# Strassen sums accumulated in three PSUM banks per unit, with the two units of a cycle interleaved

### Which function is being tuned?

```python
# attention: 4 batches, 8 heads, 576 rows, head dimension 64; its output is x, 2304 tokens x 512
def _moe_ref(x, w_gate, w_val, w_out, rms_g):      # w_gate, w_val: 512 x 1536, w_out: 1536 x 512
    rms = np.sqrt(np.mean(x * x, axis=-1, keepdims=True) + 1e-06)
    xn = x / rms * rms_g
    g = xn @ w_gate
    silu = g * (1.0 / (1.0 + np.exp(-g)))
    val = xn @ w_val
    return (silu * val @ w_out).astype(np.float32)
def _moe2_ref(x, w_in, w_out):                     # w_in: 512 x 2048, w_out: 2048 x 512
    h = x @ w_in
    g = h * (1.0 / (1.0 + np.exp(-h)))
    return (g @ w_out).astype(np.float32)
```

### What was edited?

The products of a unit are accumulated by TensorE. M1, M6, M7 and M4 go one after the other into one bank, M2 has a bank to itself, and M3 is added onto M5 in a third. ScalarE copies the first bank to SBUF after M1, after M6 and after M7, before the next product is added to it; after M4 it holds C21, which SiLU and gate read straight from PSUM. VectorE makes C11, C22 and C12 by one add each. Before, it made seven adds per unit (M6, M2, M7, M4 and M3 once each, M5 twice), and ScalarE made the copy of M1 alone. Banks are fixed instead of a ring, and the units alternate so that other products lie between a product and the next one of its bank. The T4 block is taken as B21 - T2 instead of T2 - B21, so that M4 can be added. The order in which the T blocks are split goes with the new sequence; the down-projection takes its banks in the order in which they come free.

```diff
@@ -111,10 +111,11 @@
 STAGED = {"A11": 0, "A12": 1, "A22": 2, "A21": 3, "S2": 0, "S4": 1, "S1": 2, "S3": 3}
 W_AT = {"A11": 0, "A12": 1, "A22": 2, "A21": 3, "S2": 3, "S4": 4, "S1": 5, "S3": 6}
 X_AT = {"B11": 0, "B21": 1, "B22": 2, "B12": 3, "T2": 3, "T3": 4, "T1": 5, "T4": 6}
-PLAIN_B_ORDER, B_ORDER, T_ORDER = ("B11", "B21", "B12", "B22"), ("B11", "B21", "B22"), ("T2", "T3", "T1", "T4")
+PLAIN_B_ORDER, B_ORDER, T_ORDER = ("B11", "B21", "B12", "B22"), ("B11", "B21", "B22"), ("T2", "T1", "T3", "T4")
 T_STEPS = {"T1": 1, "T3": 2, "T2": 3, "T4": 4}
 
-M_ORDER = ("M1", "M6", "M2", "M7", "M5", "M4", "M3")
+SEQUENCE = (("M1", 0), ("M1", 1), ("M2", 0), ("M6", 0), ("M6", 1), ("M5", 0), ("M7", 0), ("M7", 1), ("M2", 1), ("M5", 1),
+            ("M4", 0), ("M4", 1), ("M3", 0), ("M3", 1))
 
 OUTPUTS = ("C11", "C22", "C21", "C12")
 PLAIN_ORDER = (0, 2, 3, 1)
@@ -204,27 +206,31 @@
 
 
 
-TURNS = []
-for _g in range(NHALF):
-    TURNS.append([])
-    for _n in CYCLES_OF[_g]:
-        for _m in [OUTPUTS[i] for i in PLAIN_ORDER] if plain(_n) else M_ORDER:
-            if _n in MEAN_CYCLE.values() and _m in ("M4", "C12"):
-                TURNS[_g] += [(_n, "mean", 0), (_n, "mean", 1)]
-            TURNS[_g] += [(_n, _m, 0), (_n, _m, 1)]
-RING_AT = [0]
-for _g in range(NHALF):
-    RING_AT.append(RING_AT[_g] + len(TURNS[_g]) + BANKS_OF[_g] - 8)
-
...
-
 def bank_of(n, m, u):
-    g = HALF_OF[n]
-    return (RING_AT[g] + TURNS[g].index((n, m, u))) % 8
+
+    if m == "mean":
+        return 6 + u if plain(n) else 2 * ((n + 1) % 2) + u
+    if plain(n):
+        return 2 * PLAIN_ORDER.index(OUTPUTS.index(m)) + u
+    if m in ("M2", "C11"):
+        return 4 + u
+    if m in ("M5", "M3", "C22", "C12"):
+        return 6 + u
+    return 2 * (n % 2) + u
+
+
+def down_banks(g):
+
+    n = CYCLES_OF[g][-1]
+    if plain(n):
+        return list(range(8))
+    other, own = 2 * ((n + 1) % 2), 2 * (n % 2)
+    return [other, other + 1, 4, 5, own, own + 1, 6, 7][:BANKS_OF[g]]
 
 
 def down_bank(g, b):
 
-    return (RING_AT[g] + len(TURNS[g]) + b) % 8
+    return down_banks(g)[b]
 
 
 def nth(n, i, u=1):
@@ -1149,18 +1153,37 @@
             def m1_copy(n, u):
                 act.wait_ge(multiplied, made(n, "M1", u))
                 if n > PLAIN:
-                    act.wait_ge(c21_made, 2 * (n - 1 - PLAIN) + u + 1)
+                    act.wait_ge(c11_made, 2 * (n - 1 - PLAIN) + u + 1)
                 else:
                     act.wait_ge(sums_split, UNITS1)
                 nc.scalar.activation(first_sum(u), product(n, "M1", u), ACT.Copy).then_inc(m1_out, 1)
+
+            def m6_copy(n, u):
+
+                act.wait_ge(multiplied, made(n, "M6", u))
+                wait(act, c12_made, 2 * (n - 1 - PLAIN) + u + 1)
+                nc.scalar.activation(second_sum(u), product(n, "M6", u), ACT.Copy).then_inc(m6_out, 1)
+
+            def m7_copy(n, u):
+
+                act.wait_ge(multiplied, made(n, "M7", u))
+                act.wait_ge(hid_split, nth(n - 1, 1, u))
+                if n == CYCLES_OF[2][-1] + 1:
+                    act.wait_ge(newton, newton_before(2) + 3)
+                nc.scalar.activation(output(u, 1), product(n, "M7", u), ACT.Copy).then_inc(m7_out, 1)
 
             def silu(n, i, u):
                 if plain(n):
                     act.wait_ge(multiplied, made(n, OUTPUTS[i], 0))
                     wait(act, hid_split, nth(n, i) - 2)
                     src, to = product(n, OUTPUTS[i], 0), plain_output(0, i)
-                else:
-                    act.wait_ge((c11_made, c22_made, c21_made, c12_made)[i], 2 * (n - PLAIN) + u + 1)
+                elif OUTPUTS[i] == "C21":
+                    act.wait_ge(multiplied, made(n, "M4", u))
+                    act.wait_ge(hid_split, nth(n - 1, i, u))
+                    src, to = product(n, "M4", u), output(u, i)
+                else:
+                    made_sem = {"C11": c11_made, "C22": c22_made, "C12": c12_made}[OUTPUTS[i]]
+                    act.wait_ge(made_sem, 2 * (n - PLAIN) + u + 1)
                     src = to = output(u, i)
                 nc.scalar.activation(to, src, ACT.Silu).then_inc(silu_done, 1)
 
@@ -1219,18 +1242,34 @@
                     if plain(n):
                         plain_cycle(n, last, g)
                         continue
-                    units = range(1 if first_layer(n) else 2)
                     m1_copy(n, 0)
                     m1_copy(n, 1)
+                    silu(n, 0, 0)
+                    m6_copy(n, 0)
+                    m6_copy(n, 1)
+                    if not first_layer(n):
+                        hid_high(n, 0, 0)
                     if last:
                         w_down(g, 0)
                         w_down(g, 1)
-                    for i in range(4):
-                        for u in units:
+                    m7_copy(n, 0)
+                    m7_copy(n, 1)
+                    if first_layer(n):
+                        silu(n, 1, 0)
+                        job(("cycle", n))
+                        hid_high(n, 0, 0)
+                        hid_high(n, 1, 0)
+                        silu(n, 2, 0)
+                        hid_high(n, 2, 0)
+                        silu(n, 3, 0)
+                        hid_high(n, 3, 0)
+                        continue
+                    silu(n, 0, 1)
+                    hid_high(n, 0, 1)
+                    for i in range(1, 4):
+                        for u in range(2):
                             silu(n, i, u)
-                        if i == 1:
-                            job(("cycle", n))
-                        for u in units:
+                        for u in range(2):
                             hid_high(n, i, u)
                 if g % 2 == 1 and g + 1 < NHALF:
                     x = (g + 1) // 2
@@ -1522,46 +1561,24 @@
                     nc.vector.tensor_scalar(norm_tmp(span, 0)[:, t * TT:(t + 1) * TT], product(MEAN_CYCLE[span], "mean", t),
                                             RMS_EPS, None, ALU.add).then_inc(mean_out, 1)
 
-            def add_m6(n, u):
-                dve.wait_ge(multiplied, made(n, "M6", u))
-                dve.wait_ge(m1_out, 2 * (n - PLAIN) + u + 1)
-                wait(dve, c12_made, 2 * (n - 1 - PLAIN) + u + 1)
-                nc.vector.tensor_tensor(second_sum(u), first_sum(u), product(n, "M6", u), ALU.add).then_inc(m1_m6, 1)
-
             def output_free(n, i, u):
 
                 dve.wait_ge(hid_split, nth(n - 1, i, u))
 
             def make_c11(n, u):
                 dve.wait_ge(multiplied, made(n, "M2", u))
+                dve.wait_ge(m1_out, 2 * (n - PLAIN) + u + 1)
                 output_free(n, 0, u)
                 nc.vector.tensor_tensor(output(u, 0), first_sum(u), product(n, "M2", u), ALU.add).then_inc(c11_made, 1)
 
-            def add_m7(n, u):
-
-                dve.wait_ge(multiplied, made(n, "M7", u))
-                dve.wait_ge(m1_m6, 2 * (n - PLAIN) + u + 1)
-                dve.wait_ge(c11_made, 2 * (n - PLAIN) + u + 1)
-                nc.vector.tensor_tensor(first_sum(u), second_sum(u), product(n, "M7", u), ALU.add).then_inc(m1_m6_m7, 1)
-
             def make_c22(n, u):
                 dve.wait_ge(multiplied, made(n, "M5", u))
-                dve.wait_ge(m1_m6_m7, 2 * (n - PLAIN) + u + 1)
-                output_free(n, 1, u)
-                nc.vector.tensor_tensor(output(u, 1), first_sum(u), product(n, "M5", u), ALU.add).then_inc(c22_made, 1)
-
-            def add_m5(n, u):
-
-                nc.vector.tensor_tensor(second_sum(u), second_sum(u), product(n, "M5", u), ALU.add).then_inc(m1_m6_m5, 1)
-
-            def make_c21(n, u):
-                dve.wait_ge(multiplied, made(n, "M4", u))
-                output_free(n, 2, u)
-                nc.vector.tensor_tensor(output(u, 2), first_sum(u), product(n, "M4", u), ALU.subtract).then_inc(c21_made, 1)
+                dve.wait_ge(m7_out, 2 * (n - PLAIN) + u + 1)
+                nc.vector.tensor_tensor(output(u, 1), output(u, 1), product(n, "M5", u), ALU.add).then_inc(c22_made, 1)
 
             def make_c12(n, u):
                 dve.wait_ge(multiplied, made(n, "M3", u))
-                dve.wait_ge(m1_m6_m5, 2 * (n - PLAIN) + u + 1)
+                dve.wait_ge(m6_out, 2 * (n - PLAIN) + u + 1)
                 output_free(n, 3, u)
                 nc.vector.tensor_tensor(output(u, 3), second_sum(u), product(n, "M3", u), ALU.add).then_inc(c12_made, 1)
 
...
@@ -1646,32 +1668,35 @@
                         continue
                     if n == MEAN_CYCLE[2]:
                         split_squares(2)
-                    add_m6(n, 0)
-                    add_m6(n, 1)
                     make_c11(n, 0)
+                    if first_layer(n):
+                        make_c22(n, 0)
+                        make_c11(n, 1)
+                        gate(n, 0)
+                        make_c22(n, 1)
+                        hid_lo(n, 0, 1)
+                        gate(n, 1)
+                        hid_lo(n, 1, 1)
```

(127 more changed lines are left out.)

### What did one profiled run look like?

The page is one execution under the profiler, slowest core; times in us unless marked ns, Lnnn a source line. Parts: engine busy times, 40 slices in busy tenths (PEclk is TensorE's granted clock), DMA queues, the critical chain, the costliest instruction groups (busy, mean ns, idle before and its releaser), DMA issues.

```text
span 961.4 us, 17024 instructions
## 1 busy us (share of the span) xinstructions
PE 949.7 (99%) x6207; PEld 879.4 (91%) x6207; DVE 638.1 (66%) x1227; ACT 447.6 (47%) x988; POOL 336.2 (35%) x306
## 2 busy tenths in 40 slices
PE   8999999999999999999999999999999999999998
PEld 5777777999999999999999999989899898898996
DVE  7899896878677796886963896506837068370541
ACT  7888987344443344343332452514516155161441
POOL 6688785116015534343351351121211202113022
PEclk9999999999999999999999999999999999999999
DMA  7877775687357567576676674451464505734112
GB/s 206 256 213 213 202 186 168 255 292 285 140 199 281 229 254 256 208 260 253 232 264 228 252 269 181 186 208 34 175 252 176 199 20 197 262 155 164 77 43 89
DMA packets 74146, 192.72 MB, mean 200 GB/s; under 512 B 8464, under 2 KB 38928, under 8 KB 67920
## 3 DMA queue, kind: packets, MB, share of 16 engines
q1 hardware_dynamic: 74064, 191.64, 56.7%
HBM read 150.12 MB, written 41.49 MB: 199 GB/s over the span
## 4 chain that ended last, share of the span: by engine, by line
PE 84%; DVE 1%; issue 0%; ACT 0%; DVEq 0%
PE banks L1888 21%; PE banks L1890 21%; PE banks L1889 21%; PE banks L2020 7%; PE banks L2021 7%; PE banks L2019 7%; PE banks L1830 1%; PE banks L1797 0%; PE banks L1732 0%; DVE scratch L1580 0%; PE banks L1810 0%; DVE x_sb L1381 0%; PE banks L1745 0%; DVE probs L1318 0%; DVE pta L1330 0%
## 5 line engine op out<-in xcount | busy, mean ns | idle before, releaser
L1888 PE MATMUL banks<-xb,wu 128*128 128x384 f32 x864 | 289.0, 334 | 0.0
L1890 PE MATMUL banks<-xb,wu 128*128 128x384 f32 x864 | 288.7, 334 | 0.0
L1889 PE MATMUL banks<-xb,wu 128*128 128x384 f32 x864 | 288.6, 334 | 0.0
L867 POOL TENSOR_TENSOR wd<-stage_d,wd 128x512 fp32r<-128x512 f32 x84 | 119.2, 1425 | 468.9 <-ACT wd L1081 468.9
L1888 PEld LDWEIGHTS banks<-xb,wu 128*128 128x128 f32 x864 | 162.2, 188 | 0.4
L1889 PEld LDWEIGHTS banks<-xb,wu 128*128 128x128 f32 x864 | 162.2, 188 | 0.2
L1890 PEld LDWEIGHTS banks<-xb,wu 128*128 128x128 f32 x864 | 162.2, 188 | 0.0
L1165 ACT ACTIVATE scratch<-scratch 128x384 f32<-128x384 f32 x144 | 75.3, 523 | 113.2 <-DVE scratch L1538 51.4
L1174 ACT ACTIVATE hid_main<-scratch 128x384 fp32r<-128x384 f32 x144 | 72.2, 517 | 117.6 <-DVE scratch L1580 117.6
L1081 ACT ACTIVATE wd<-stage_d 128x512 fp32r<-128x512 f32 x84 | 51.6, 630 | 141.0 <-PE banks L2021 100.3
L1587 DVE TENSOR_TENSOR hid_main<-scratch,hid_main 128x384 fp32r<-128x384 f32 x144 | 88.3, 627 | 40.6 <-ACT hid_main L1174 36.3
(11 more groups left out here) (184 smaller groups left out, 1648.8 us busy)
## 6 DMA issues: line engine op xcount, KB each, us to landing
wu<-kept SPq DMA_DIRECT2D x48, 1792.0 KB, 9.8
stage_d<-w SPq DMA_DIRECT2D x84, 256.0 KB, 3.0
kept<-ws SPq DMA_DIRECT2D x14, 1024.0 KB, 5.2
kept<-wu SPq DMA_DIRECT2D x12, 768.0 KB, 4.0
cum_b<-cum_dram SPq DMA_DIRECT2D x30, 256.0 KB, 4.2
kept<-xb SPq DMA_DIRECT2D x6, 1024.0 KB, 5.1
kept<-ws SPq DMA_DIRECT2D x8, 768.0 KB, 6.6
v_sb<-v_p SPq DMA_DIRECT2D x16, 320.0 KB, 3.5
```

The lines of the kernel that those rows point to most:

```text
L867: nc.gpsimd.tensor_tensor(wd[:, d % 2, 1, :], stage_d[:, d % 2, :], f32(wd[:, d % 2, 0, :]), ALU.subtract).then_inc(wd_split, 1)
L1888: nc.tensor.matmul(dst, w_hi_part, m_hi, start=start, stop=False)
L1889: nc.tensor.matmul(dst, w_hi_part, m_lo, start=False, stop=False)
L1890: return nc.tensor.matmul(dst, w_lo_part, m_hi, start=False, stop=stop)
```

### How long did it take before?

| | |
|---|---|
| time, median of 3 | 963.23 us |
| profiled execution | 963.13 us, its span 961.4 us |
| TensorE matmul busy | 949.7 us (99%) |
| TensorE weight load busy | 879.4 us (91%) |
| VectorE busy | 638.1 us (66%) |
| ScalarE busy | 447.6 us (47%) |
| GpSimd busy | 336.2 us (35%) |
| granted TensorE clock | 1.00 in every stretch |

### Did it help?

Change in run time: +1.7%.

The kernel with the change takes 979.92 us (median of 4, 979.20 to 980.38) against 963.21 us: a ratio of 1.0173, with a 95% interval from 1.0155 to 1.019. It is slower by 16.7 us.

A forecast was written before the change was run, and what follows sets the result against it. TensorE was taken to bound the kernel wherever the change acts: 963.2 us before, plus 0 for removed VectorE adds, plus at most some tenths for rare late copies, gave 963.4 us, range 962.7 to 965.8.

The forecast's parts named there:

- TensorE bounds the kernel: In both stretches shown, one per layer, TensorE is busy 50.00 of 50 us; its listed waits all stand in attention.
- fewer VectorE sums would gain nothing: Four of seven VectorE adds per unit go; VectorE, busy 36.74 and 34.97 of 50 us, is off the path: gain 0 us.
- M6 after M1 is the reuse to look at: Unit 0's M6 must wait for ScalarE's M1 copy; the tightest reuse, with 3.1 us of products between M3 and M6.
- The distances given for the other reuses: M7 on M6, M4 on M7 and M3 on M5 have two to four products between.
- the slack of the M1 copy: At cycle boundaries the first M1 copy is done 2.4 us after M3, leaving an estimated 0.5 to 0.7 us.
- The rival: Late subtracts or ScalarE's queue hold M1's copy 0.3 us past slack at 14 boundaries: 967.4 us; slower overall 0.24.
- fall earlier in the cycle: ScalarE's four more copies per cycle, some 0.45 us each, come earlier in the cycle than the M1 copy.

The follow-up runs named there:

- the kernel with the earlier gate: Changed kernel with unit 1's M2 in fourth place, C11, its gate and low part before C22, and M1 and M6 copies ahead: 967.84 us.

### Why was the prediction wrong?

The prediction was 963.4 us, within 0.2% of before; the measured time is 979.92 us, 16.7 us slower.

**The main cause.** In the changed kernel M6 is added into the bank of M1 and must wait for ScalarE's copy of M1. In the first layer ScalarE reaches that copy only behind the last high part of the cycle before, which waits for VectorE's last gate, and VectorE is late because GpSimd works beside it. TensorE waits 11.8 us there, at all eight places where one Strassen cycle follows another. With the restarts (0.28 us each) and the clock after the longest wait, this is 15.6 of the 16.5 us by which the spans differ. Two opposite experiments show the two parts. With the queues as changed but GpSimd's squares and its preparation of the second layer's weights cut to 8 columns, the kernel took 963.32 us. With all of GpSimd's work kept, the M1 and M6 copies put ahead of what needs VectorE, and only two of GpSimd's squares begun a few microseconds later, it took 963.65 us. Either takes the whole loss away. The order of ScalarE's queue alone (M1 and M6 copies ahead) gave 964.94 us.

**What held.** That TensorE bounds the kernel and that fewer VectorE sums would gain nothing: VectorE's busy time fell from 638.1 to 548.4 us, and the version with copies and squares moved is no faster than the kernel before (ratio 1.0002, 0.9993 to 1.0011). That M6 after M1 is the reuse to look at, and that the second layer has slack: not one wait stands there. The distances given for the other reuses, "two to four products", are two (M7 on M6), three (M4 on M7) and six or three (M3 on M5); nothing hung on that.

**The step that failed.** The prediction took the slack of the M1 copy (how much earlier it is done than M6 could start), "an estimated 0.5 to 0.7 us", from a boundary between cycles of the second layer, where the copies start at 666.08, and let it stand for all 14 boundaries. In the first layer the tail is another: a gate on VectorE stands between the SiLU and the high part, and GpSimd prepares weights beside it. So there is no slack in the first layer: against where M6 would stand, the copy is 1.3 or 1.4 us late at six of its eight boundaries, 2.8 us at one and 3.5 us at the first. The trace of the kernel before already had the number:

```profile
381.88 0.49 ACT L1155 ACTIVATE scratch<-banks 128x384 f32<-128x384 f32 x1 [1.07 <-PE banks L1890]
```

```profile
398.97 0.53 ACT L1174 ACTIVATE hid_main<-scratch 128x384 fp32r<-128x384 f32 x1 [1.29 <-DVE scratch L1580]
399.40 0.85 ACT L1155 ACTIVATE scratch<-banks 128x384 f32<-128x384 f32 x2
```

The first row is the M1 copy of a half's first cycle, which starts as soon as M1 ends, at 381.8. A cycle is 84 matmuls of 0.173 us, so the next cycle's M1 ends at 396.4, and its copy starts at 399.40, 3.0 us after it. In the second layer it was 0.8 us (last C12 sum at 664.24, M1 one product of 1.03 us later, copies at 666.08). The copy at 399.40 is done at 399.9, while M6 could start at 396.4 + 2 x 1.04 = 398.5. That is a wait of 1.4 us, which the ring of eight banks hid. The same sum at the first boundary (copies at 332.12, M1's end at 327.0, a cycle of 14.5 us after the first copy at 312.52) gives 3.5 us. The changed kernel waited 4.3 us at the first and 0.97 to 1.17 us at the others of idle time, 0.28 us less than each one cost.

**The rival was the right mechanism.** The prediction named VectorE's subtracts of 2.09 us and the gate behind them as the strongest way to the other side, but priced it at 0.3 us for each of 14 boundaries, 967.4 us in all. With the restart it was 1.2 to 1.4 us at seven boundaries, and 6.2 us, clock included, at one. It also took a long subtract for something that happens "sometimes": one of 1.54 to 2.10 us stood ahead of each of the eight boundaries of the first layer, because GpSimd's subtract starts there each time, released by the weight job on ScalarE.

**How much the new order adds.** The kernel before, with only this wait added and M2 put ahead of M6 so that three products lie between M1 and M6, took 971.77 us and waited 4.7 us; the changed kernel with the same distance took 976.5 us and waited 9.4 us. So the wait alone is enough for about half of the waiting. The prediction had looked at the new order of the queues and found that ScalarE's additional copies "fall earlier in the cycle". It had not asked where the gates go: C11 of the second unit is now made after the ninth product, and all four gates fall behind it, into its last five products and later. No run moved the gates alone, so that they are the other half is not shown.

### What carries over to other kernels?

When a bank, or any buffer, is reused sooner, look up in the trace how late its reader runs now, at every kind of place where it occurs, and not at one: the copy ran 3 to 5 us late in one layer and 0.8 us in the other, and the ring of banks hid both. An engine's queue is as late as its latest entry, so a copy that frees something for the critical engine should stand ahead of whatever waits for a third engine; here that alone took the time from 979.92 to 964.94 us. And removing work from an engine that is not the limit buys nothing, while new waits of the limiting engine are paid in full, the restart and the clock on top.

### What did the runs show of the hardware?

VectorE's slow operations are those with two inputs in SBUF that begin while a GpSimd instruction runs; operations with one input in PSUM kept their 0.54 to 0.55 us in the same stretch. In the changed kernel GpSimd was at work from 330.80 to 332.80:

```profile
329.06 1.66 POOL L881 TENSOR_TENSOR late_square<-x_sb 128x768 f32<-128x768 f32 x1
330.80 2.00 POOL L888 TENSOR_TENSOR late_sum<-late_sum,late_square 128x768 f32<-128x768 f32 x1
```

The C12 sum with a bank as input took 0.54 us at 331.06 and the gate with two SBUF inputs 1.51 us at 331.70. The gate of C21 shows it best, since the change lets it read PSUM: 0.55 us at 329.32, where the gate at 325.46 took 1.82 us. The Trainium skill, in the GPSIMD Engine Reference under "1. Specifications", says that GpSimd's SBUF interfaces are shared with VectorE and contended by VectorE instructions with two SBUF inputs; these rows agree.

The rows also show how long such a VectorE operation takes: until about 0.42 us after the end of the GpSimd instruction that it met. The gate from 331.70 ends at 333.21 and GpSimd's sum at 332.80; VectorE's subtract from 400.38 (1.54 us long) ends at 401.92 and GpSimd's instruction from 399.25 at 401.50. All 29 two-input operations on 128x384 that began inside a GpSimd instruction in the changed kernel after 300 us ended 0.41 to 0.43 us after it. The 18 beside which GpSimd's instruction began later kept 0.56 us, like this gate, which began 0.02 us before GpSimd's subtract:

```profile
399.23 0.56 DVE L1602 TENSOR_TENSOR scratch<-scratch 128x384 f32<-128x384 f32 x1
399.25 2.25 POOL L841 TENSOR_TENSOR ws<-stage_u,ws 128x768 fp32r<-128x768 f32 x1 [16.04 <-ACT ws L1059]
```

In these rows, what VectorE loses at such a meeting is what is left of the GpSimd instruction when its own begins.

Whether a pause costs clock was not the same each time. After 4.28 us of idle TensorE did 21 matmuls in 5 us at a granted 0.66, at intervals of 0.32 us where 0.17 is usual. In the kernel with the earlier gate an idle time of 2.12 us was followed by 0.74 and 0.69 over two stretches of 3 us. In the kernel before with the added wait, one of 2.81 us was followed by 1.00 (the last row):

```profile
514.00:517.00 3.00, 2.78 (x12) 2.79 (x13) 0.00 (x0) 0.00 (x0) 1.40 (x2) 0.74 1.00 406
517.00:520.00 3.00, 3.00 (x14) 3.00 (x13) 0.00 (x0) 0.00 (x0) 0.00 (x0) 0.69 0.94 375
```

```profile
332.00:335.00 3.00, 2.37 (x14) 2.40 (x15) 2.05 (x2) 0.87 (x3) 1.23 (x1) 1.00 1.01 430
```
